# Moving the weight blocks of the first chunk, and giving its first group another bank

## The edit

Three things. (1) Only six blocks are split among the early units instead of seven, and none ahead of unit 0; in unit 3 DVE splits one and GpSimd none. (2) Ten blocks are left for the first chunk, in another order, at the ends of steps 0, 1, 2, 4, 6, 8, 9, 10, 13 and 15; steps 3 and 11, in which DVE pools k and q of a unit, have none. (3) Group 0 of the first chunk is written to output bank Y[1] instead of H[0], and PE waits for the fourth unit's xT and od only ahead of group 1. SyncE's loads are moved to match.

```diff
-ORDER = [0, 1, 2, 3, 4, 5, 6, 8, 9, 10, 11, 7, 12, 13, 14, 15]
-POOL_PIECES = [1, 3, 5, 6]
-LATER_PIECES = [2, 4, None, None]
-BY_POOL = sorted(POOL_PIECES)
+ORDER = [0, 1, 2, 3, 4, 5, 8, 9, 10, 11, 12, 6, 13, 7, 14, 15]
+POOL_PIECES = [0, 2, 4, None]
+LATER_PIECES = [1, 3, 5, None]
+BY_POOL = [i for i in POOL_PIECES if i is not None]
-CHUNK_PIECES = {0: 7, 1: 8, 2: 9, 3: 10, 4: 11, 8: 12, 9: 13, 10: 14, 11: 15}
+CHUNK_PIECES = {0: 6, 1: 7, 2: 8, 4: 9, 6: 10, 8: 11, 9: 12, 10: 13, 13: 14, 15: 15}
...
+        def hidden(s, first):
+            return Y[1] if first and s == 0 else H[s % 2]
...
+                    if first and s == 1:
+                        pe.wait_ge(xT_ready, EARLY + 1)
+                        pe.wait_ge(od_ready, EARLY + 1)
                     pe.wait_ge(r_ready, FC * c + s + 1)
...
-                        r = pe_halves(pe, H[s % 2][:, 0:CT], win, xs, ...
+                        r = pe_halves(pe, hidden(s, first)[:, 0:CT], win, xs, ...
...
-                    for i in ((3, 4), (5, 6), (7, 8), ())[n]:
+                    for i in ((3,), (4,), (5,), (6, 7))[n]:
                         load_piece(i)
...
+                load_piece(8)
                 load_piece(9)
...
                 act_kT(act, 0, AT[0])
-                act_piece(act, 0)
...
                 dve_centre(dve, 0, AT[0])
-                dve_piece(dve, 0)
...
-                pe.wait_ge(xT_ready, EARLY + 1)
-                pe.wait_ge(od_ready, EARLY + 1)
                 pe.wait_ge(gate_loaded, 16)
                 pe_chunk(pe, 0, FIRST_PLAN, first=True)
```

More of the change, by code:

```diff
@@ L560, in pe_chunk @@
                             pe.wait_ge(xs_lo, KC * c + kk + 1)
-                        r = pe_halves(pe, H[s % 2][:, 0:CT], win, xs, lambda w: w[:, s // 2, kk, s % 2 * 128:(s % 2 + 1) * 128],
+                        r = pe_halves(pe, hidden(s, first)[:, 0:CT], win, xs, lambda w: w[:, s // 2, kk, s % 2 * 128:(s % 2 + 1) * 128],
                                       lambda x: x[:, kk, :], kk == 0, kk == KC - 1)
@@ L615, in act_chunk @@
                     act.wait_ge(g_ready, FC * c + s + 1)
-                    act.activation(r_sb[:, s % 2, :], H[s % 2][:, 0:CT], ACT.Relu, bias=minus[:, :]).then_inc(r_ready, 1)
+                    act.activation(r_sb[:, s % 2, :], hidden(s, first)[:, 0:CT], ACT.Relu, bias=minus[:, :]).then_inc(r_ready, 1)
                     act.activation(c_sb[:, s % 2, :], c_sb[:, s % 2, :], ACT.Square, bias=half[:, :], scale=0.5).then_inc(q_ready, 1)
@@ L642, in dve_chunk @@
                     dve.wait_ge(g_ready, FC * c + s + 1)
-                    dve.tensor_scalar(c_sb[:, s % 2, :], H[s % 2][:, 0:CT], -1.0, 1.0, ALU.max, ALU.min).then_inc(c_ready, 1)
+                    dve.tensor_scalar(c_sb[:, s % 2, :], hidden(s, first)[:, 0:CT], -1.0, 1.0, ALU.max, ALU.min).then_inc(c_ready, 1)
                 f = s - 1
@@ L864, in _ @@
                     pool_probs(pool, n)
-                    pool_piece(pool, POOL_PIECES[n])
+                    if POOL_PIECES[n] is not None:
+                        pool_piece(pool, POOL_PIECES[n])
                 pool.wait_ge(xs_lo, EARLY)
@@ L906, in _ @@
                     act_pT(act, n, T)
-                    act_piece(act, POOL_PIECES[n])
+                    if POOL_PIECES[n] is not None:
+                        act_piece(act, POOL_PIECES[n])
                     act_pdT(act, n, T)
```

## What the kernel has to compute

```python
# attention: 4 batches, 8 heads, 576 positions, head size 64, factor 4
q_d, k_d, v_d = (t.reshape(B, H, S // 4, 4, D).mean(axis=3) for t in (q, k, v))
out_up = np.repeat(sm_attn(q_d, k_d, v_d), 4, axis=2)
mask = np.abs(pos[:, None] - pos[None, :]) < 4
scores = np.where(mask, scale * q @ k.T, -1e9)
x = (out_up + softmax(scores) @ v)           # as (2304, 512)
# dense pair: w_in (512, 2048), w_out (2048, 512)
h = x @ w_in
g = np.where(h >= 1, h, np.where(h <= -1, 0.0, (h + 1) ** 2 / 4))
x = g @ w_out
# then 8 experts with capacity routing: w1 (8, 512, 1024), w2 (8, 1024, 512)
```

## The kernel as it stood

| | |
|---|---|
| median of 3 runs | 888.5 us (882.15 to 889.38) |
| the profiled execution | 886.19 us, span 884.4 us |
| PE busy | 829.6 us, 94% |
| DVE, ACT, POOL busy | 59%, 46%, 36% |
| mean granted TensorE clock | 0.961 |
| early units alone | 0 to 54.4 us of the span |
| first chunk | 55.7 to 123.4 us |

### Its profile

How to read it: one execution, slowest core, us unless ns; L and a number is a source line. 1 busy time by engine, 2 the same in 40 slices (tenths; PEclk the granted TensorE clock), 3 DMA queues, 4 the chain that set the end, 5 groups by cost and what they waited for, 6 DMA issues and landing times. The chain is left out here.

```text
span 884.4 us, 21026 instructions
## 1 busy us (share of the span) xinstructions
PE 829.6 (94%) x7620; PEld 752.0 (85%) x7620; DVE 517.9 (59%) x1420; ACT 408.8 (46%) x1005; POOL 320.6 (36%) x331
## 2 busy tenths in 40 slices
PE   7989999999999999999999999928999999999995
PEld 5777888889889898888898989827999999999995
DVE  4768856756755665663534344367766776776520
ACT  4566545445535544544444444303454455455451
POOL 6662112202211220230000000007686786887871
PEclk9799999999989999999999999957999999999998
DMA  9976421331221223201101000005624624624700
GB/s 205 254 190 152 116 72 36 93 79 42 64 79 53 61 83 79 65 1 38 49 1 48 0 24 2 24 3 217 218 93 162 234 81 171 234 86 167 235 28 27
DMA packets 99301, 85.49 MB, mean 97 GB/s; under 512 B 63664, under 2 KB 71856, under 8 KB 99248
## 3 DMA queue, kind: packets, MB, share of 16 engines
q1 hardware_dynamic: 93808, 74.74, 29.0%
q0 software_dynamic: 3072, 9.44, 3.7%
q10 hardware_dynamic: 2368, 0.59, 0.4%
HBM read 70.60 MB, written 14.16 MB: 96 GB/s over the span
## 5 line engine op out<-in xcount | busy, mean ns | idle before, releaser
L520 PE MATMUL PS<-xs,W 128*128 128x256 f32 x1728 | 239.0, 289 | 1.3 <-DVE xT L430 1.3
L520 PEld LDWEIGHTS PS<-xs,W 128*128 128x128 f32 x1728 | 227.5, 194 | 12.5 <-issue 3.5
L520 PE MATMUL PS<-W,g 128*128 128x512 f32 x864 | 223.7, 396 | 5.4 <-DVE g L652 4.7
L520 PEld LDWEIGHTS PS<-W,g 128*128 128x128 f32 x864 | 152.4, 188 | 36.8 <-DVE g L652 8.2
L616 ACT ACTIVATE scratch<-PS,minus 128x256 f32<-128x256 f32 x144 | 68.3, 475 | 220.9 <-DVE scratch L643 220.9
L643 DVE TENSOR_SCALAR scratch<-PS 128x256 f32<-128x256 f32 x144 | 61.0, 424 | 119.5 <-PE PS L520 119.1
L439 POOL TENSOR_TENSOR P<-P,top 128x640 f32<-128x640 f32 x11 | 13.9, 1263 | 242.7 <-DVE top L389 242.7
L1483 POOL TENSOR_TENSOR w1s<-w1r,w1s 128x512 fp32r<-128x512 f32 x64 | 80.4, 1286 | 31.6 <-ACT w1s L1389 31.4
L1502 POOL TENSOR_TENSOR w2s<-w2r,w2s 128x512 fp32r<-128x512 f32 x64 | 81.8, 1293 | 5.8 <-ACT w2s L1413 4.9
L1306 PE MATMUL PS<-exs,w1s 128*128 128x288 f32 x256 | 81.6, 319 | 0.6 <-DVE exs L1430 0.6
L1306 PE MATMUL PS<-ehs,w2s 128*128 128x288 f32 x256 | 81.0, 317 | 1.0 <-POOL w2s L1502 1.0
(11 more groups left out here) (192 smaller groups left out, 1406.7 us busy)
## 6 DMA issues: line engine op xcount, KB each, us to landing
w1r<-in_moe_w SPq DMA_DIRECT2D x16, 1024.0 KB, 6.1
w2r<-in_moe_w SPq DMA_DIRECT2D x16, 1024.0 KB, 7.4
vd<-in_v SPq DMA_DIRECT2D x16, 288.0 KB
xt<-xT SPq DMA_DIRECT2D x16, 288.0 KB, 2.2
y<-scratch SPq DMA_DIRECT2D x18, 256.0 KB, 2.1
vw<-in_v SPq DMA_DIRECT2D x34, 128.0 KB, 2.7
scratch<-in_moe_w_in SPq DMA_DIRECT2D x8, 512.0 KB, 5.9
scratch<-in_moe_w_out SPq DMA_DIRECT2D x8, 512.0 KB, 4.3
```

Source lines behind the costliest of these rows:

```text
L520: r = pe.matmul(psum, wsel(w[i]), xsel(x[j]), start=first and t == 0, stop=last and t == 2)
```

## Forecast, written ahead of the run

The prediction took TensorE, nearly without a gap in the first 124 us, as the bound. Its terms, 0.8 - 1.2 + 3.4 + 2.5 + 0.5 = +6.0, were taken as +5: 893.5 us, range 885 to 900.

## Measured

Slower: a run takes 0.73% more time than it did.

| | before | after |
|---|---|---|
| median of 30 runs | 884.6 us | 891.37 us |
| ratio, 95% interval | | 1.0073 (1.0061 to 1.0085) |
| span of the profiled execution | 884.4 us | 890.7 us |
| PE busy | 829.6 us | 829.7 us |
| mean granted TensorE clock | 0.961 | 0.955 |

The changed kernel is 0.73% slower, about 6.5 us. PE does the same work for the same time (829.6 and 829.7 us); it waits more. All ratios leave out executions in a slow state, here one of the kernel before that took 1977.95 us and stands among those of the experiments.

The account below looks back on a forecast made before the run.

Parts of the forecast that it names:

- The discount from +6.0 to +5: Whole kernel: the summed loss of +6.0 us was taken as +5, since PE may find slack in part of it.
- Group 0 in another bank: Chunk opening: the 1.30 us wait before the first group goes, but P's transposes still start at 60.55, released by GpSimd: 0.
- The block taken out ahead of unit 0: Early units: removing it frees only DVE and ACT, while GpSimd is busy with vp until then: 0.
- The sixth block in unit 3: Early units: its DVE part, 1.2 us, comes ahead of unit 3's denominators; some 0.8 reach the unit's end: +0.8 us.
- Step 3 without its block: First chunk: PE's 1.20 us wait for DVE's g at 76.13 goes: -1.2 us.
- The block at step 6: First chunk: ACT's copy behind exponentials delays DVE and step 7's low part of g: +2.4, about +1 more at step 8.
- The block at step 13: Late first chunk: it stands behind exponentials in the same way as the block at step 6: +2.5 us.
- that at step 15: End of the first chunk: the block there costs perhaps +1 us, counted as 0.5 in the sum.
- A better clock: Chunk start: a steadier PE clock could save 3 to 4 us, with DVE's delays hidden behind matmuls: 884 us.

## Looking back

### Why the prediction was right

The forecast was a slowdown of about 5 us, summed up as +6.0, and 893.5 us in a range of 885 to 900. Measured were 6.5 us more (ratio 1.0073, where +5 on 888.5 is 1.0056) and 891.37 us. The median of before came out at 884.6, 3.9 us below the three runs that the forecast started from. So the difference was a little small and the time a little high, and that the time came within 2.1 us is in part luck. The discount from +6.0 to +5, for slack that PE might find, wasn't borne out.

**Main cause, shown.** The blocks at steps 6 and 13 of the first chunk make the low part of g late. ACT takes such a block only behind a unit's exponentials, DVE waits for it in its queue (2.96 us idle at step 6), and only then come step 7's instructions, the low part among them, for which PE stands 2.04 us; near the end of the chunk it stands 1.70 and 2.39 us, where before it stood 1.50 once. With only the steps of the blocks changed in the kernel before, it took 890.25 us, ratio 1.0067 (1.0041 to 1.0094). With the blocks of the changed kernel moved off those steps and all else kept, it took 888.35 us, ratio 1.0022 (1.0000 to 1.0045); the kernel before took 885.82 us beside them. Together they account for the whole: 0.67% from the steps and 0.22% from all the rest are 0.89%, against 0.73% measured, which the intervals allow. The cost has two parts: ACT's place behind the exponentials, and DVE's own 1.23 us in a step that also has the denominators. With ACT's copy put ahead of the exponentials the kernel took 888.38 us, ratio 1.0031 (1.0010 to 1.0052); which part is the larger isn't shown.

Point by point:

- *Group 0 in another bank gives nothing, since P's transposes of the fifth unit wait for GpSimd.* Right. Those transposes start 6.84 us after the start of the fourth unit's last products with the old bank and wait put back in the changed kernel, 6.85 us with the change, and 6.84 in the kernel before.
- *The block taken out ahead of unit 0 gives nothing.* Not isolated. GpSimd's first sum of v took 1.50 us beside DVE's block before, and takes 0.72 without it. The first transposes of P start at 15.68 us in place of 16.12, and at 15.05 to 16.26 in three more kernels without that block, against 16.29 in one more with it. GpSimd's sums of v follow a transfer and stay in the way; no gain of this can be followed to the end of the early part.
- *The sixth block in unit 3 costs 0.8 us.* The size was near in the profiled run, 1.14 us (61.69 against 60.55 at P's transposes), but by luck: it is not one term, and it varies. The forecast saw DVE's 1.2 us ahead of the denominators, which shows as a 0.45 us wait for GpSimd's Pd. It missed that the sixth block is loaded late: ACT waits 2.00 us for it ahead of the third unit's od, and PE's wait for the xT behind it goes from 0.32 to 2.45 us. ACT's wait is 1.20 us in the kernel with ACT's copies ahead of the exponentials and 1.39 with the old bank; it is absent with the blocks off steps 6 and 13, whose early units ran later, and in the kernel before. The low clock fell at other places in each execution, and P's transposes start at 61.69 to 63.65 us in the four kernels with the changed early units, at 60.55 and 61.21 in the two with the old ones. How the 0.22% splits was not tried.
- *Step 3 without its block gives 1.2 us.* Right: 1.17 us in the profiled execution of the changed kernel and of the three others without a block at step 3, to 0.01 us.
- *The block at step 6 costs 3.4 us.* Right: 3.44 us with the steps changed alone, 9.53 - 5.85 = 3.68 us in the changed kernel, where two groups at low clock (2.07 and 2.75 us in place of 1.54 and 1.59) take the place of the second wait, 1.10 us, and add a little. The mechanism was also as told: 2.21 us up to the first output group and 1.23 to the next, where the forecast had +2.4 and about +1. With ACT's copy ahead of the exponentials, PE's first wait fell to 0.34 us, but 1.74 us of the cost at step 6 stayed: the exponentials are about half of it, and the block in one step with the denominators is the other half.
- *The block at step 13 costs 2.5 us and that at step 15 0.5 (called perhaps 1, counted as 0.5).* Right, in the sum and in the split. From the output group behind step 6's losses (at 93.48, before at 89.83) to the y transposes it is 131.51 - 93.48 = 38.03 us, against 124.83 - 89.83 = 35.00, so 3.03 us. With a block at step 15 and none at step 13 that end grew by 0.40 us; with one at step 13 and none at step 15 the waits of 1.70 and 2.39 us were there to 0.01. That leaves some 2.6 us for step 13.
- *A better clock could bring the kernel to 884 us.* It did not. The mean granted clock was 0.955 in the profiled run against 0.961 before; over all executions its median was 0.9625, and in the fastest (887.48 us) it was 0.972.

The sum of the trace, at the y transposes: +1.14 (start) - 1.17 (step 3) + 3.68 (step 6) + 3.03 (steps 13 and 15) = +6.68 us, and 131.51 - 124.83 is 6.68. It is a sum over one execution of each kernel. What lies behind the chunk varied as well: with only the steps changed, the y transposes were 7.19 us late and the end 4.0.

### What to carry to other kernels

Work handed from one engine to a second in their fixed queues should be put where the first engine is free at that moment, not only where the second has little to do: here blocks were moved off the steps with DVE's poolings onto the steps with ACT's exponentials, 2.96 us of idle DVE at step 6. For each slot, read the chain in both timelines (the first engine's end, then the second's length, then what is queued behind) against the time at which the bottleneck wants the last of it. Starting the bottleneck earlier gains nothing while its next wait is for something that has not moved: group 0 started 0.64 us after the start of the fourth unit's last products in place of 2.01, and the transposes behind it still came 6.85 us after it, before 6.84.

### What the runs showed of the hardware

TensorE's granted clock stood at its lower level through stretches in which PE worked without a gap, and at different places in executions of the same early code. Windows of the changed kernel (columns: stretch, length, busy time of PE and its weight loads, DVE, ACT, POOL, then PEclk, DMA share, GB/s):

```profile
16.00:22.00 6.00, 6.00 (x63) 4.89 (x63) 1.98 (x3) 2.64 (x4) 3.44 (x2) 0.50 1.11 217
...
34.00:46.00 12.00, 9.71 (x149) 8.06 (x147) 7.43 (x15) 7.18 (x19) 9.77 (x11) 1.00 0.91 195
```

PE was 6.00 of 6.00 us busy at a clock of 0.50, the lower of its two levels (1.2 and 2.4 GHz), and 9.71 of 12 us busy at 1.00; in the kernel before, 34 to 46 us had 0.75 at 11.87 us busy. Ahead of the low stretch stood a wait of 1.82 us. The view doesn't catch every such stretch: before, the five transposes of P at 16.12 took 1.33 us, as long as the 1.32 here and not the 0.77 of full clock, and 16 to 22 us still reads 1.00. In all three kernels with the early group 0 the clock was low in group 2 (2.68 to 2.77 us in place of 1.67 to 1.68), behind waits of 1.24 and 1.59 us; with the old bank it was not. Nor does a wait always bring it: behind the 2.45 us at 47.29 in the changed kernel PE ran at full clock. What sets it isn't shown here.

DVE's instructions with both inputs in SBUF take longer beside GpSimd: the low part of g (128x256) took 0.42 us alone and 0.96 or 1.36 us while GpSimd was at P, Pd or its sums of v. The Trainium skill, page "SBUF — State Buffer", section "Who interferes with whom", says that a DVE instruction with two SBUF inputs contends with a GpSimd instruction that reads SBUF, since its second input comes through the read interface that they share. The rows agree, and it goes both ways: GpSimd's first sum of v took 1.50 us beside DVE's split of a block in the kernel before, and 0.72 us in the changed kernel, which has no block there.
